# A third place for raw expert pieces, and the low parts of the dense weights spread over VectorE's later work

**Profile.** One profiled execution on the slowest core, in us unless ns is written; L12 is line 12 of the kernel. 1 busy time (PEld: TensorE's weight loads), 2 busy tenths in 40 slices (PEclk: granted clock), 3 DMA queues, 4 the chain that ended last, 5 costly groups with the idle time before them and its releaser, 6 DMA issues.

```text
span 1014.9 us, 26407 instructions
## 1 busy us (share of the span) xinstructions
PE 911.1 (90%) x10692; PEld 797.1 (79%) x10693; DVE 508.5 (50%) x1045; ACT 274.4 (27%) x505; POOL 296.3 (29%) x544
## 2 busy tenths in 40 slices
PE   4668999989899898999999999999549999999995
PEld 4657877878788787788878888888448999999995
DVE  6977774654555663575457643433652222222221
ACT  3221332323223232322233232323202222222221
POOL 4001324322333333323333333334211222222221
PEclk9998999989999899999999999999859999999998
DMA  8973648565776548567864666445377211271110
GB/s 316 350 204 85 196 137 220 193 187 186 210 229 199 182 155 220 189 181 224 199 215 149 206 193 203 155 126 172 109 264 249 72 39 47 66 259 47 41 37 24
DMA packets 143124, 170.87 MB, mean 168 GB/s; under 512 B 100511, under 2 KB 108577, under 8 KB 141488
## 3 DMA queue, kind: packets, MB, share of 16 engines
q0 software_dynamic: 32976, 115.44, 33.7%
q1 hardware_dynamic: 110048, 53.97, 20.6%
HBM read 100.69 MB, written 68.88 MB: 167 GB/s over the span
## 4 chain that ended last, share of the span: by engine, by line
PE 67%; DVE 12%; DMA 10%; issue 3%; ACT 3%; SPq 1%; POOL 1%; POOLq 1%; DVEq 0%; ACTq 0%
PE pab L564 12%; PE pab L566 11%; PE pab L565 11%; DMA work<-we_in 5%; PE pto L564 3%; PE pto L566 3%; PE pto L565 3%; DMA wbuf<-expert_split_scratch 3%; DVE work L1058 2%; PE px L496 2%; PE pto L610 2%; DVE work L1062 2%; PE px L553 2%; PE px L564 2%; PE px L566 2%
## 5 line engine op out<-in xcount | busy, mean ns | idle before, releaser
L1467 POOL DMA_DIRECT2D expert_split_scratch<-work x128 | 69.5, 543 | 402.2 <-DVE work L1111 402.0
L564 PE MATMUL pab<-wbuf,x_hi 128*128 128x512 f32 x432 | 182.0, 421 | 1.6 <-DVE x_lo L1121 1.2
L565 PE MATMUL pab<-wbuf,x_hi 128*128 128x512 f32 x432 | 173.4, 401 | 0.0
L566 PE MATMUL pab<-wbuf,x_lo 128*128 128x512 f32 x432 | 173.3, 401 | 0.0
L1111 DVE TENSOR_TENSOR work<-work 128x384 fp32r<-128x384 f32 x128 | 73.2, 572 | 132.6 <-ACT work L799 132.4
L564 PE MATMUL pto<-wbuf,g_hi 128*128 128x392 f32 x288 | 102.8, 357 | 11.7 <-DVE g_lo L1134 11.7
L564 PEld LDWEIGHTS pab<-wbuf,x_hi 128*128 128x128 f32 x432 | 83.2, 193 | 20.9 <-DVE x_lo L1121 1.6
L566 PEld LDWEIGHTS pab<-wbuf,x_lo 128*128 128x128 f32 x432 | 83.2, 193 | 20.0
L799 ACT ACTIVATE work<-work 128x384 fp32r<-128x384 f32 x128 | 66.3, 522 | 120.0 <-DMA work<-we_in 119.7
L566 PE MATMUL pto<-wbuf,g_lo 128*128 128x392 f32 x288 | 98.5, 342 | 0.0
L565 PE MATMUL pto<-wbuf,g_hi 128*128 128x392 f32 x288 | 98.3, 341 | 0.0
(11 more groups left out here) (179 smaller groups left out, 1661.0 us busy)
## 6 DMA issues: line engine op xcount, KB each, us to landing
expert_split_scratch<-work POOLq DMA_DIRECT2D x256, 192.0 KB, 3.3
work<-we_in POOLq DMA_DIRECT2D x128, 192.0 KB, 3.9
work<-a_in POOLq DMA_DIRECT2D x12, 1792.0 KB, 8.6
wbuf<-expert_split_scratch SPq DMA_DIRECT2D x24, 768.0 KB, 6.0
work<-a_in SPq DMA_DIRECT2D x12, 512.0 KB, 5.1
inverse_in_scratch<-work SPq DMA_DIRECT2D x12, 512.0 KB, 6.2
work<-a_in SPq DMA_DIRECT2D x6, 768.0 KB, 6.8
wbuf<-wm_in POOLq DMA_DIRECT2D x4, 1152.0 KB, 17.8
```

What stands on the lines that cost most here:

```text
L564: pe.matmul(o, a_hi, w_hi, start=first, stop=False)
L565: pe.matmul(o, a_hi, w_lo, start=False, stop=False)
L566: return pe.matmul(o, a_lo, w_hi, start=False, stop=last)
L1467: pool.dma_start(ws_hi[e, c], s_hi[j % 2].bitcast(F32)).then_inc(s_hs[j % 2], 16)
```

**Timings so far.**

| what | value |
| --- | --- |
| median of 3 runs | 1016.4 us (1015.82 to 1018.64) |
| profiled execution: its own time | 1016.67 us |
| its span | 1014.9 us |
| PE busy | 911.1 us (90%) |
| DVE busy | 508.5 us (50%) |
| ACT busy | 274.4 us (27%) |
| POOL busy | 296.3 us (29%) |
| DMA on the chain that ended last | 10% of the span |

**Computes.**

```python
def _attn_ref(q, k, v, beta):                 # 4 batches, 8 heads, 768 tokens, 48 wide
    k_n = k / (norm(k) + 1e-06)
    for t in range(S):
        y[:, :, t] = einsum('bhd,bhde->bhe', q[:, :, t], state)
        v_old = einsum('bhde,bhd->bhe', state, kt)
        state = state + bt * einsum('bhd,bhe->bhde', kt, vt - v_old)
def _moe_ref(x, w_a, w_b, w_out):             # 3072 x 384, 384 x 1536 twice, 1536 x 384
    return (x @ w_a) * (x @ w_b) @ w_out
def _moe2_ref(x, modality_id, w_gate, modality_bias, w1, w2):   # 8 experts, top 1
    logits = x @ w_gate + modality_bias[modality_id]
    e_idx, gate_w = argmax(logits), softmax(logits)[e_idx]
    for e in range(8):
        out[mask] = gate_w[mask, None] * (maximum(x[mask] @ w1[e], 0) @ w2[e])
def reference(...):                           # one after the other
    return _moe2_ref(_moe_ref(_attn_ref(...)))
```

**Patch.** The raw pieces of the expert weights get three places instead of two. Piece j uses place j modulo 3, its load waits for the low part of piece j - 3, and GpSimd issues it right after the stores of piece j - 3. The high and low parts keep two places each. In the beginning VectorE makes dense low parts 3 to 11 before the first slot; parts 12 to 14 come after the first `g_form` of that slot, and 15 to 17 after the second.

```diff
+RAW_PLACES = 3
@@
-        raw = rb.take(2, SPLIT2)
+        raw = rb.take(RAW_PLACES, SPLIT2)
@@
-        s_raw = [S["raw0"], S["raw1"]]
+        s_raw = [S["raw0"], S["raw1"], S["raw2"]]
@@
             def hi_expert(j):
-                act.wait_ge(s_raw[j % 2], 16 * (j // 2 + 1))
+                act.wait_ge(s_raw[j % RAW_PLACES], 16 * (j // RAW_PLACES + 1))
                 if j >= 2:
                     act.wait_ge(s_hs[j % 2], 16 * (j // 2))
-                copy(s_hi[j % 2], raw[:, j % 2, :]).then_inc(S["hi"], 1)
+                copy(s_hi[j % 2], raw[:, j % RAW_PLACES, :]).then_inc(S["hi"], 1)
@@
                 if j >= 2:
                     dve.wait_ge(s_ls[j % 2], 16 * (j // 2))
-                dve.tensor_tensor(s_lo[j % 2], raw[:, j % 2, :], s_hi[j % 2].bitcast(F32), ALU.subtract
+                dve.tensor_tensor(s_lo[j % 2], raw[:, j % RAW_PLACES, :], s_hi[j % 2].bitcast(F32), ALU.subtract
@@
                 g_form(t, 0)
                 if t >= 1:
                     take_logits(t - 1)
+                if n == 1:
+                    for i in range(12, 15):
+                        lo_dense(i)
                 if n < STEPS:
                     sub_part(n, EARLY)
                 g_split(t, 0)
                 lo_piece(n, 1)
                 g_form(t, 1)
+                if n == 1:
+                    for i in range(15, ND):
+                        lo_dense(i)
@@
             x_split(0)
-            for i in range(3, ND):
+            for i in range(3, 12):
                 lo_dense(i)
             odd_slot(1)
@@
             def load_expert_piece(j):
-                if j >= 2:
-                    pool.wait_ge(S["lo"], ND + j - 1)
-                pool.dma_start(raw[:, j % 2, :], we_in[j]).then_inc(s_raw[j % 2], 16)
+                if j >= RAW_PLACES:
+                    pool.wait_ge(S["lo"], ND + j - RAW_PLACES + 1)
+                pool.dma_start(raw[:, j % RAW_PLACES, :], we_in[j]).then_inc(s_raw[j % RAW_PLACES], 16)
@@
                     store_expert_piece(j)
-                    if j + 2 < MORE:
-                        load_expert_piece(j + 2)
+                    if j + RAW_PLACES < MORE:
+                        load_expert_piece(j + RAW_PLACES)
@@
-            load_expert_piece(0)
-            load_expert_piece(1)
+            for j in range(RAW_PLACES):
+                load_expert_piece(j)
             triangle(0)
```

More of the change, by code:

```diff
@@ L225, in build @@
         da0 db0 da1 db1 do0 do1 do2
-        lsb ost small wt0 wt1 wt2 wt3 wt4 wt5 wt6 wgm wgh wgl rch rexp rex rpe rtab grow tabmm raw0 raw1 hi lo wdone hs0 hs1 ls0 ls1 rord
+        lsb ost small wt0 wt1 wt2 wt3 wt4 wt5 wt6 wgm wgh wgl rch rexp rex rpe rtab grow tabmm raw0 raw1 raw2 hi lo wdone hs0 hs1 ls0 ls1 rord
         w1a w1b w2a w2b aside cx0 cx1 cxtr cxh cxl h1 hsb hsb1 htr hh hl omm osb gcur sc0 sc1 tabs pch"""
```

**After the run.** New time over old: 0.9846, so faster.

| what | before | after |
| --- | --- | --- |
| median beside each other on one chip (4 runs each) | 1017.47 us | 1001.01 us (998.79 to 1006.05) |
| ratio of the runs | 1 | 0.9846 (95% interval 0.9805 to 0.9887) |
| profiled execution: time, span | 1016.67, 1014.9 us | 1000.83, 999.1 us |
| PE busy | 911.1 us | 904.0 us |
| mean granted clock | 0.964 | 0.972 |

The kernel is 15.7 us faster (11.5 to 19.8). A second measurement of the same two kernels, among the experiments, gave 0.9883 (0.9849 to 0.9917), which is 11.8 us (8.4 to 15.3). Two of its six times of the changed kernel, 1000.83 and 998.79 us, are also times of the first, so the two measurements may not be quite independent.

What follows compares the result with a forecast made beforehand. The prediction took TensorE to be held up by VectorE's low parts at the start and by late low parts of g in the middle: 6 + 8 = 14 us, from 1016.4 to 1002 us, range 993 to 1012.

Steps and rivals of the forecast that it cites:

- The beginning: Before the first transposes: TensorE's idle 4.87 us and about 1.8 us of slow clock go; 6 us kept.
- The doubt: At the start: VectorE's chain before the subtraction at 102.68 eats the start's gain; part of the 1021 us rival.
- The middle: First stage's expert pieces: earlier raw loads shorten TensorE's waits for g's low part; 6 us plus 2 us for clock.
- 6 of TensorE's 11.7 us of waits for g's low part: In the middle, seven places where TensorE waits for g's low part: 6 us of 11.7 us taken as gain.
- 2 us of clock: In the middle, stretches from 140 to 440 show granted clock 0.95 to 0.98; 2 us more gain.
- The sum of 14 us: Whole kernel: 6 us from the beginning plus 8 us from the middle, 1016.4 to 1002 us.
- The 1.7 us for each long wait: In the middle: store issued 1.06 us before the old load, landing in 3.3 against 3.9 us; some 1.7 us gained.
- The rival: Earlier loads lengthen queue waits for stores and attention's transfers, and VectorE's chain eats the start's gain: 1021 us; slower 0.06.

**Why the prediction was right.**

The main cause: VectorE and ScalarE held TensorE up less, in two places of the first stage. The time fell from 1017.5 to 1001.0 us, by 15.7 us (ratio 0.9846, 0.9805 to 0.9887), and measured again by 11.8 us (0.9883, 0.9849 to 0.9917). With the new beginning alone the kernel was 7.0 us faster (0.9931, 0.9908 to 0.9954). With the third raw place alone it was 5.9 us faster (0.9942, 0.9920 to 0.9965). The product of the single ratios is 0.9873, so the two parts add up to the whole.

- **The beginning, predicted 6 us, measured 7.0 (4.7 to 9.3).** VectorE made 15 low parts of the dense weights before the first product of g. TensorE stood still for 4.87 us for that product and then ran its next matmuls 0.43 us apart instead of 0.23. With nine parts ahead, the product starts at 74.5 instead of 80.0 us, TensorE waits 0.5 us, and its matmuls stay at 0.23 us. The doubt was whether VectorE's own chain up to the subtraction at 102.68 would eat the gain, since it still has the same work. It did not: VectorE had stood idle for 1.84 us for ScalarE's copy and 2.59 us for TensorE in the first slot, and the six moved parts (5.4 us) filled such idle time. The subtraction came 7.3 us earlier, and the lead was not given back later.
- **The middle, predicted 8 us, measured 5.9 (3.5 to 8.1).** The mechanism was that a third raw place moves ScalarE's wait from the raw load to the store of the piece two before, which lands a little earlier. It was right. With two raw places ScalarE waited 119.7 us for raw loads that GpSimd issued behind two stores. With three it waits 59.6 us, now for that store. That the store would take over as the limit is shown twice. With a third place for the high and low parts as well, the waits for stores vanished, TensorE's wait for g's low part fell to 0.2 us, and the kernel reached 0.9764 (0.9734 to 0.9794). With four raw places instead, ScalarE's wait for stores was again 59.6 us and the time the same as with three (0.9889 against 0.9883).
- **The term that was probably too large.** The 8 us were 6 of TensorE's 11.7 us of waits for g's low part, a share for which the prediction gives no working, and 2 us of clock, whose figures (a granted clock of 0.95 to 0.98) are in the trace, but not in the rows that it names. The wait for g's low part did fall, to 5.1 us and in a second trace of the changed kernel to 6.7. But TensorE then waited elsewhere: for ScalarE's copy between two products of attention (4.2 us before, 7.2 and 5.2 in the two traces) and for the transfer of the inverted blocks (none before, 2.3 and 4.1). I had counted the fall and not where TensorE would wait next. All its waits and the time at half clock, from 112 us to the end of the first stage's matmuls, in one trace each, are:

  | kernel | TensorE's waits | at half clock | waits and half of the slow time |
  | --- | --- | --- | --- |
  | before | 28.0 us | 20.4 us | 38.2 us |
  | changed | 25.3 us | 13.6 us | 32.1 us |
  | new beginning alone | 26.2 us | 13.6 us | 33.0 us |
  | third raw place alone | 21.8 us | 10.2 us | 26.9 us |
  | changed, third place for the parts too | 15.3 us | 3.4 us | 17.0 us |

  The last column is an estimate of what both cost, since at half clock TensorE gets through half the work. From before to changed it falls by 6.1 us, and the profiles gained 5.8 us there; with the third place for the parts it falls by 15.1 us more, and that profiled execution was 16.7 us shorter. So a good half of the middle's gain from before to changed is, in this pair of traces, clock and not waits. It also falls by 5.2 us with the new beginning alone, which has no third place, in an execution of 1003.3 us where the median was 1006.7: single traces differ by chance about as much as they gain, and how the gain divides between waits and clock stays open. The size of the place rests on the ratios.
- **Some luck in the sum.** The terms were 1 us too small and 2 us too large, both within their intervals, and the errors have opposite signs. The sum of 14 us lies between the two measurements of the whole, 15.7 and 11.8 us.
- **The 1.7 us for each long wait came from medians, and hid a tail.** The prediction worked them out as the distance between the old load and the store that takes its place: issued 1.06 us earlier, and 0.6 us quicker to land. ScalarE's waits fell by 60.1 us over 58 places, 1.0 us each. A store of the parts lands in 3.3 us in the median. In one place of the kernel after it took far longer, shown by the chain from 395 us:

```profile
395.00 8.69 DMA expert_split_scratch<-work
...
403.77 0.53 ACT work L800
404.31 0.02 issue
404.33 0.56 DVE work L1112
404.89 0.63 DVE g_lo L1135
...
405.56 0.69 PE pto L565
```

  GpSimd's timeline of the kernel after shows what was issued ahead of that store on the same queue, a load of 1792 KB at 393.53:

```profile
393.00 0.54 POOL L1469 DMA_DIRECT2D work<-we_in  x1
393.53 0.54 POOL L1447 DMA_DIRECT2D work<-a_in  x1
395.00 0.55 POOL L1474 DMA_DIRECT2D expert_split_scratch<-work  x1 [0.92 <-DVE work L1112]
```

  This is TensorE's longest wait for g's low part, 4.0 us of the 5.1, and the granted clock was half from 404.3 to 411.1 us, around its end. The large load landed at 403.20 us and the store at 403.69. The same holds at each of the ten large loads between 110 and 725 us in the kernel before: the store of a high part issued 1.7 to 3.4 us behind one landed 0.2 to 0.5 us after it. How long such a store takes is then set by how soon it follows the load, and by the load. In the second trace of the changed kernel and in the one with four raw places, stores 0.5 and 0.8 us behind this load took 9.6 and 9.3 us, and TensorE's longest wait for g's low part was 5.5 and 4.7 us. With the third place alone the store came 3.4 us behind it and took 6.1 us, and TensorE's longest such wait was 1.4 us. The Trainium skill ("DMA: Bandwidth & Descriptors", section "Two DMAs through the same engine are not ordered") says that within one queue of one DMA engine descriptors start in order, though they are pipelined. These places agree with it. No run moved the load alone, so what the tail costs in time is not measured.
- **The rival, a slower kernel through earlier loads on the queue** (1021 us), did not come about in the time. The median time to landing of the stores is 3.3 us in both kernels, that of the raw loads 3.9 before and 4.0 after. A little of its mechanism is there: the wait for the inverted blocks, and the store close behind the large load.
- **Not foreseen: about 1 us at the end of the first stage.** Before, VectorE waited 1.73 us for the last expert piece ahead of the last logits, and took those 6.6 us after the last transposes of g. With the third place, alone or with the new beginning, it took them 5.5 us after; with the new beginning alone 6.6 us. So this gain belongs to the third place.

What stays open: how the wait at the copy between attention's products can be shortened. In the kernel after, the chain between 138 and 157 us runs through transfers of SyncE's queue before it reaches that copy:

```profile
138.27 6.43 DMA inverse_out_scratch<-work
...
147.16 3.34 SPq L342
150.50 0.05 issue
150.55 4.05 DMA x_scratch<-work
...
155.07 1.30 ACT work L800 x2
156.37 0.04 issue
156.41 0.88 PE pr L529 x64
```

The store of the dense layer's output (L342) stands behind the store of the inverses in SyncE's order, and ScalarE needs it to have landed. ScalarE's wait for it grows as the others shrink: 22.1 us before, 29.1 with the change, 37.0 with the third place for the parts too. No run took it away.

**What to carry to other kernels.**

A ring of buffers that is loaded, worked on and stored has more than one wait, and in this kernel a further place paid only at the transfer that lands last: three raw places gave 5.9 us, a fourth nothing, a third place for the parts nothing with two raw places and some 12 us with three (0.9764 against 0.9883). Before adding a place, find when each transfer that the next copy needs was issued, and take the gain as the distance to the second-latest, not the whole wait. Take that distance from the places themselves and not from medians, and look where the waiting engine will wait next. On a queue that also carries large loads, look how soon a small store is issued behind one. Where one engine does a block of work ahead of the first thing that another needs, put only what is needed in front; the rest costs little if the first engine waits later in the same stretch.

**What the runs showed of the hardware.**

- In the kernel before, TensorE's granted clock was half, its lower level of 1.2 GHz, from 78.9 to 85.7 us: it fell during the stop of 4.87 us, and the matmuls after the stop started 0.43 us apart for about 4 us, those before it 0.23 us. In the kernel after, with 0.51 us of waiting there, it was full, 2.4 GHz, from 69.8 to 209.7 us.
- A 192 KB store issued on GpSimd's queue behind a load of 1792 KB landed with that load. In all ten places of the kernel before (110 to 725 us) the high part's store landed 0.2 to 0.5 us after the load, whether it had been issued 1.7 us behind it (7.6 us to landing) or 3.4 us (4.3 to 6.9 us).
- Transfers of the same size on the same queue differ widely in time to landing: the stores of 192 KB took 2.2 to 7.6 us in the kernel before and 2.1 to 8.7 us in the kernel after (110 to 725 us; there the trace has the landing of half of them), with 3.3 us in the median. Large loads explain a part of it: of the 26 stores that took over 5.5 us in the kernel before, 7 were issued over 20 us after the last one.
